# Scattering a tile's result one tile later on GpSimd's queue

**Trace summary.** How to read it: one execution, slowest core, us unless ns; L and a number is a source line. 1 busy time by engine, 2 the same in 40 slices (tenths; PEclk the granted TensorE clock), 3 DMA queues, 4 the chain that set the end, 5 groups by cost and what they waited for, 6 DMA issues and landing times.

```text
span 806.8 us, 14445 instructions
## 1 busy us (share of the span) xinstructions
PE 782.4 (97%) x5119; PEld 510.5 (63%) x5120; DVE 469.2 (58%) x629; ACT 455.2 (56%) x859; POOL 354.3 (44%) x357
## 2 busy tenths in 40 slices
PE   7999999999999999999999999998899999999996
PEld 6887887887887887887887876742233333333333
DVE  5786766765765866866876764814333434344432
ACT  4776776776766766766766763143345344354431
POOL 3985665665665665666666712012111111111111
PEclk9999999999999999999999999999999999999999
DMA  6543243242243252353554002988884979733220
GB/s 236 164 137 100 87 141 99 85 151 93 81 156 95 75 161 80 101 157 84 188 166 124 23 16 55 363 248 237 249 261 111 285 210 258 209 102 106 78 65 20
DMA packets 67462, 114.07 MB, mean 141 GB/s; under 512 B 27518, under 2 KB 44944, under 8 KB 67411
## 3 DMA queue, kind: packets, MB, share of 16 engines
q1 hardware_dynamic: 44547, 88.85, 35.1%
q10 hardware_dynamic: 19296, 14.30, 6.6%
q0 software_dynamic: 3568, 10.23, 4.1%
HBM read 90.78 MB, written 9.99 MB: 125 GB/s over the span
## 4 chain that ended last, share of the span: by engine, by line
PE 79%; DMA 7%; issue 5%; ACTq 4%; ACT 2%; DVE 1%; POOL 0%; POOLq 0%; SPq 0%; DVEq 0%
PE psum L600 16%; PE psum L639 16%; PE psum L670 14%; PE psum L1515 8%; PE psum L1536 7%; PE psum L627 4%; DMA wbuf<-in_w 3%; DMA early_x<-x_rows,src_now 3%; PE psum L706 2%; PE psum L654 2%; PE psum L688 2%; PE psum L674 2%; ACTq L1358 1%; PE psum L1434 1%; DMA in_lane<-early_x 1%
## 5 line engine op out<-in xcount | busy, mean ns | idle before, releaser
L985 DVE TENSOR_REDUCE negmax<-psum 128x1 f32<-128x1152 f32 x144 | 195.4, 1358 | 65.7 <-PE psum L600 47.4
L600 PE MATMUL psum<-kstack,qstack 128*128 128x384 f32 x756 | 165.2, 354 | 0.2
L639 PE MATMUL psum<-ident,probs 128*128 128x128 f32 x1152 | 159.5, 274 | 0.7 <-ACT pT L771 0.4
L771 ACT ACTIVATE pT<-psum 128x512 f32<-128x512 f32 x192 | 114.7, 598 | 55.7 <-PE psum L639 55.3
L639 PEld LDWEIGHTS psum<-ident,probs 128*128 128x128 f32 x1152 | 134.0, 140 | 14.1 <-issue 6.2
L1515 PE MATMUL psum<-wbuf,xgT 128*64 x288 | 128.8, 600 | 8.2 <-ACT second L1373 6.3
L1517 PE MATMUL psum<-second,xgT 128*64 128x512 f32 x288 | 128.8, 600 | 0.0
L600 PEld LDWEIGHTS psum<-kstack,qstack 128*128 128x128 f32 x756 | 127.8, 190 | 0.7 <-ACT probs L779 0.7
L779 ACT ACTIVATE probs<-psum,negmax 128x768 f32<-128x768 f32 x128 | 115.7, 904 | 17.7 <-DVE negmax L985 17.5
L1536 PE MATMUL psum<-wbuf,shared 128*64 x272 | 119.6, 592 | 2.3 <-DVE shared L1739 2.3
L1538 PE MATMUL psum<-second,shared 128*64 128x512 f32 x272 | 119.6, 592 | 0.0
(11 more groups left out here) (268 smaller groups left out, 979.1 us busy)
## 6 DMA issues: line engine op xcount, KB each, us to landing
wbuf<-in_w SPq DMA_DIRECT2D x64, 512.0 KB, 5.9
qraw<-in_q_t SPq DMA_DIRECT2D x31, 576.0 KB, 3.9
kraw<-in_k_t SPq DMA_DIRECT2D x30, 576.0 KB, 4.0
vraw<-in_v_t SPq DMA_DIRECT2D x16, 576.0 KB, 4.3
in_lane<-shared ACTq DMA_DIRECT2D x68, 128.0 KB, 3.9
x_rows<-x_out SPq DMA_DIRECT2D x32, 128.0 KB, 2.2
second<-in_w SPq DMA_DIRECT2D x8, 512.0 KB, 6.0
in_lane<-early_x ACTq DMA_DIRECT2D x64, 64.0 KB
```

Of the source, the lines that this page charges most:

```text
L600: last = nc.tensor.matmul(dst[:, third, 0:THIRD], qstack[p % 2][:, part, tile_cols(side, i)], kstack[p % 2][:, side, third * THIRD:(third ...
L639: last = nc.tensor.transpose(dst[:, i * P:(i + 1) * P], probs[side][:, i, c * P:(c + 1) * P], ident[:])
L771: nc.scalar.activation(pT[:, c, :], bank(f, c), ACT.Copy).then_inc(bank_free(f, c), 1)
L985: nc.vector.tensor_reduce(negmax[:, p % 2, col:col + 1], slot(f, i)[:, :, 0:THIRD], AX.XY, ALU.max, negate=True).then_inc(max_ready, 1)
```

**Starting point.**

| what | value |
|---|---|
| median of 3 runs | 805.33 us (804.58 to 809.51) |
| the profiled execution | 809.18 us, span 806.8 us |
| TensorE busy, whole span | 782.4 us (97%) |
| TensorE's granted clock, mean | 0.997 of full |
| TensorE waits from 560 us on: for ScalarE's copy of the first-layer weights | 6.3 us in 4 waits, longest 3.9 us |
| the same window: all other waits that the view lists | 0.4 to 1.0 us each |
| gather (`early_x<-x_rows,src_now`) from issue to landing | median 4.4 us |
| scatter (`out<-shared,dst_now`) from issue to landing | median 3.5 us |

**Task.**

```python
for b in range(B):
    prev_e = -1
    for s in range(S):
        fresh_e = int(np.argmax(logits[b, s]))
        if s == 0 or local_gate[b, s] < 0.5:
            e = fresh_e
        else:
            e = prev_e if prev_e >= 0 else fresh_e
        prev_e = e
        ls = logits[b, s] - logits[b, s].max()
        p = np.exp(ls)
        p /= p.sum() + 1e-09
        h = np.maximum(x[b, s] @ w1[e], 0.0)
        out[b, s] = p[e] * (h @ w2[e])
```

**Change tried.** In GpSimd's order the gather for tile t+3 is followed by the scatter of tile t-1 instead of the scatter of tile t. For that the gather of tile 4 is taken out of the loop and stands ahead of the scatter of tile 0, the loop begins at 2, and one more scatter stands behind it. A fourth tile count is computed for its index. What the DMAs carry is the same, and so is the number of them.

```diff
-    bounds_i = sb("bounds_i", [1, EXPERTS + 3], I32)
-    bounds = sb("bounds", [1, EXPERTS + 3], I32)
-    firsts, counts = bounds[:, 0:EXPERTS], bounds[:, EXPERTS:EXPERTS + 3]
+    bounds_i = sb("bounds_i", [1, EXPERTS + 4], I32)
+    bounds = sb("bounds", [1, EXPERTS + 4], I32)
+    firsts, counts = bounds[:, 0:EXPERTS], bounds[:, EXPERTS:EXPERTS + 4]
...
             gather(t)
             if t == 2:
                 early_scatter(1)
+        pool.wait_ge(x_crossed_in, CROSSED * 2)
+        gather(4)
         scatter(0, first=True)
         count = tile_count(pool)
-        with pool.Fori(1, SLOTS - 2) as t:
+        with pool.Fori(2, SLOTS - 2) as t:
             with pool.If(t + 2 < count):
                 pool.wait_ge(x_crossed_in, CROSSED * (t + 1))
                 gather(t + 3)
-                scatter(t)
+                scatter(t - 1)
         last = tile_count(pool, less=1)
         nc.gpsimd.tensor_copy(dst_last[:], dst_i[:, bass.ds(last, 1)])
+        scatter(tile_count(pool, less=3))
         scatter(tile_count(pool, less=2))
...
-        for less in range(3):
+        for less in range(4):
```

**Effect.** The kernel now needs 1.9% more time.

The changed kernel takes 821.3 us in the median (4 runs, 819.4 to 825.1), the kernel before 805.4 us (4 runs, 804.6 to 809.5). The ratio is 1.0193, 95% interval 1.0143 to 1.0243: slower by about 2%, where +1.2 us was forecast. The profiled execution of the changed kernel is the slowest of its four (825.1 us), so sums from its trace come out a little above the 15.9 us between the medians.

What follows compares the result with a forecast made beforehand. TensorE was taken to set the pace in the expert stage. Losses of 1.2 and about 1 us (+2.2) less a 1.0 us gain made about +1.2 us: 806.5 us predicted, range 803.8 to 810.5.

Steps and rivals of the forecast that it cites:

- The mechanism: Expert stage: scatter goes out only after the gather ahead lands, so VectorE's save of y, then h, then TensorE run late.
- the first swapped pair: Gather for tile 4 ahead of tile 0's scatter: save of y about 9 us later, TensorE loses 1.2 us.
- The end of the program: The last scatters at the kernel's end: claimed not to move.
- the scatter's flight while weights are loading: Time from a scatter leaving GpSimd to its landing in the expert stage, taken as 3.5 us.
- The wait behind it: TensorE's loss one tile after the first swapped pair (gather at 589.2, 6.8 us of flight): about 1 us more.
- From then on TensorE is 2.2 us later against the gathers and the delays just fit: After the first two swapped pairs: TensorE's lag of 2.2 us lets later delays fit, so no further loss was counted.
- The gain that was counted: Stage of heavy weight loads: gathers go 1.4 us earlier, swallowing most of a 1.0 to 2.0 us wait near 708 us.
- The strongest way to be slower: Gathers stretched to 8 us on six tiles, each holding TensorE 2.5 us: 820 us; slower by over 1% had chance 0.06.

**Why the prediction was wrong.**

**The main cause.** The change makes the kernel 1.9% slower because the scatter of a tile's result now leaves GpSimd only after the gather ahead of it has landed, and the one y buffer stays held until that scatter has landed too. VectorE saves the next y late (58.5 us of waiting for scatters, none before), its transpose of h behind that save is late, and TensorE waits for h: 13.8 us ahead of the second layer instead of 2.3 us (0.9 us of the growth stands ahead of any swapped pair), and 5.5 us more of busy time because part of those matmuls ran at half clock. With the scatters just as late but two y buffers in turn the kernel took 0.9998 of the time before (interval 0.9967 to 1.0030), and the wait for h was 0.4 us. With one buffer and the scatter issued 1.3 us behind its gather, both index copies ahead of one drain, it took 0.9989 (0.9954 to 1.0023).

**What was right.** The mechanism was forecast step by step: GpSimd's second indirect DMA held until the first has landed, the save of y held by the scatter, the transpose of h late, TensorE waiting. Only what holds the second DMA was put too widely: the forecast said that GpSimd issues an indirect DMA once the previous one has landed, and it is the drain between them, since without it the scatter left 0.30 us behind the gather's instruction. For the first swapped pair the numbers held too: the scatter was forecast near 582.2 us and left at 582.43, the transpose was to end near 590.4 and ended at 590.50, the wait was to be 1.2 us and was 1.43. Part of this is luck: the gather went out 1.1 us later than in the sum (576.67 for 575.54) and flew 0.9 us shorter (4.9 for 5.8). With that first pair alone swapped TensorE came to the same tile 2.8 us earlier, and the same late save cost it 4.2 us. The end of the program did not get longer, as forecast: from the last tile's first layer to the end it took 28.6 us before (778.22 to 806.8) and 28.3 us after (794.91 to 823.2).

**The term that was mis-sized: the scatter's flight while weights are loading.** The sum took 3.5 us, the median over the stage. The scatter of the second swapped pair left at 597.37, close to the forecast (589.2 + 6.8 + 0.9 = 596.9), but flew 7.0 us, with the DMA engines 0.80 busy in the mean over its flight. The wait behind it was forecast at about 1 us and was 4.31 us; a flight of 3.5 us takes 3.5 us off it and leaves 0.8. The trace of the kernel before could have told this: its scatters flew 2.7 to 6.8 us, and the first three of them 6.8, 4.7 and 4.9 us. The scatter at 677.93 flew 5.5 us; that explains 2.0 of the 5.5 us lost there. A median over a stage is the wrong figure for a DMA that flies mostly in its crowded part.

**The step that failed: "From then on TensorE is 2.2 us later against the gathers and the delays just fit".** TensorE did become later, but the gathers became later with it, and a wait of 5.54 us for h came behind the pair at 669 us, where the sum had nothing. Before, the gather at 658.04 was issued as VectorE saved h at 658.09; in the changed kernel the same two stand at 669.03 and 669.08. By 669 us TensorE was 11 us late and had gained no slack. The chain of the changed kernel shows what held that gather:

```profile
638.03 6.92 DMA wbuf<-in_w
...
651.39 6.30 DMA wbuf<-in_w
...
657.95 0.07 ACT second L1376
...
659.51 0.56 ACTq L1361
...
661.41 6.43 DMA in_lane<-early_x
...
677.93 5.53 DMA out<-shared,dst_now
```

The weight loads wait for TensorE's progress (this expert's first load went out at 632.78, at 623.57 before, and both times a second-layer matmul had released it), ScalarE's copy waits for the weights, the crossing of x stands behind that copy in ScalarE's order, the next gather waits for the crossing, and the scatter for the gather. That these links put this gather late is read from the trace; no run isolated them.

**The term that was left out: the clock.** The trace of the kernel before already had it: behind its wait of 3.9 us matmuls started every 0.85 us instead of 0.43, and the granted clock was 0.53 over 581.0 to 584.5 us. The sum counted only waits. In the changed kernel the granted clock was 0.77 of full over 605 to 620 us and 0.89 over 680 to 710 us, both 1.00 before: the lower of its two levels, 1.2 GHz instead of 2.4, for some microseconds behind the waits of 4.3 and 5.5 us. It is a third of the loss, 5.5 of 17 us. In "TensorE: Matmul & The Clock Gate", section "Part 1: The HAM clock gate", the Trainium skill gives these two levels and says that the choice between them follows how busy the engine has lately been. The steps of 0.85 and 0.43 us and the granted clock of 0.50 over 688 to 693 us agree.

**The gain that was counted.** The gathers were to go earlier, since they no longer queue behind a scatter, and to take about 1.0 us off the waits on ScalarE's weight copy. The idle of GpSimd between index copy and gather did fall (32.4 us in sum before, 20.2 us after), and the wait of 0.96 us near 708 us is gone, as forecast. But others changed too, one of 1.64 us at 661.85 among them, and the first layer's wait was 8.3 us in sum against 8.2: nothing came of it.

**The sum, put right.** On the profiled executions the forecast of +1.2 us misses 15.2 of 16.4 us. The flight of the second scatter accounts for 3.5 us of it, the wait behind the late gather for 5.5, the clock for 5.5, and the gain that did not come for 1.0; together that is 15.5 us.

**The strongest way to be slower** named 820 us, by TensorE held 2.5 us on six tiles. The time was right and the account was not: VectorE was held by the scatter six times, TensorE for long only twice. It had a chance of 0.06. The forecast's own sum already left TensorE waiting at the first pair with a flight of 3.5 us, and scatters of up to 6.8 us stood in the trace of the kernel before; with both in view a chance that small was not earned.

**What to carry to other kernels.**

When an order on one queue is changed, ask of the DMA that moves back which buffer it frees and who writes that buffer next; the price is there, not on the queue. Size its flight by the stretch in which it will fly (here 7.0 us instead of the median 3.5), and ask of each long new wait of TensorE what the matmuls behind it cost at half clock (here 5.5 us of busy time behind waits of 4.3 and 5.5 us). If the later DMA is wanted, give it a second buffer, or copy both index columns ahead of one drain; both took the loss back here within the interval, but neither made the kernel faster than before.

**What the runs showed of the hardware.**

GpSimd's drain behind an indirect DMA lasted until that DMA had landed: in the changed kernel each of the 15 scatters that follow a gather left 0.9 us after the landing of its gather, and GpSimd stood 1.8 to 7.8 us for it. When no drain stood between the two it stood 0.30 us.

Two indirect DMAs sent 1.3 us apart flew side by side: the scatter landed 0.6 to 4.7 us behind its gather, in the median 1.1 us. It took up to 8.0 us to land (median 3.9), but a scatter sent alone, with two y buffers, also took up to 7.8 us. In "DMA: Bandwidth & Descriptors", section "Two DMAs through the same engine are not ordered", the Trainium skill says that within one queue of one DMA engine descriptors start in order but are pipelined. That no scatter landed ahead of its gather fits this; it does not prove it, and no run here separated it from the weight loads beside it.

The lower clock came behind waits of TensorE of 2.8, 4.3 and 5.5 us (the changed kernel), 3.9 us (the kernel before), 2.8 and 2.9 us (with all but the first pair swapped) and 2.7 and 4.2 us (with the first pair alone; there the granted clock was 0.72 over 590 to 596 us). Behind waits of 1.4, 2.0, 2.1, 2.5 and 2.6 us in the same kernels the matmuls started every 0.43 us, as at full clock.
